# Clustered attention on one core: query and key turned together in fp32, two heads' outputs turned in one product

**Trace summary.** The page is one execution under the profiler, slowest core; times in us unless marked ns, Lnnn a source line. Parts: engine busy times, 40 slices in busy tenths (PEclk is TensorE's granted clock), DMA queues, the critical chain, the costliest instruction groups (busy, mean ns, idle before and its releaser), DMA issues.

```text
span 1014.8 us, 18284 instructions
## 1 busy us (share of the span) xinstructions
PE 997.9 (98%) x6650; PEld 920.8 (91%) x6650; DVE 610.4 (60%) x1355; ACT 445.0 (44%) x862; POOL 425.1 (42%) x349
## 2 busy tenths in 40 slices
PE   8999999999999999999999999999999999999997
PEld 7889999999988999999999889999889998899996
DVE  6788888888867455556044445554486554455543
ACT  6888888888830111113342323323343323333220
POOL 4423233232201111112456757556567765575552
PEclk9999999999999999999999999999999999999999
DMA  5232323223155555556722121121222321221201
GB/s 138 78 78 71 84 72 85 78 79 83 31 126 183 184 182 182 182 182 202 249 81 84 42 84 66 60 84 55 71 63 83 125 83 42 83 73 53 83 1 63
DMA packets 87313, 99.63 MB, mean 98 GB/s; under 512 B 18096, under 2 KB 57040, under 8 KB 87248
## 3 DMA queue, kind: packets, MB, share of 16 engines
q1 hardware_dynamic: 84960, 92.38, 30.1%
q0 software_dynamic: 2288, 6.36, 1.9%
HBM read 79.81 MB, written 6.32 MB: 85 GB/s over the span
## 4 chain that ended last, share of the span: by engine, by line
PE 93%; DVE 2%; ACT 2%; POOL 1%; issue 1%; DMA 0%; POOLq 0%; DVEq 0%
PE ps_y L1569 10%; PE ps_y L1570 10%; PE ps_y L1568 10%; PE ps_h L1595 8%; PE ps_y L1610 8%; PE ps_h L1570 7%; PE ps_h L1568 7%; PE ps_h L1569 7%; PE ps_t L1449 6%; PE ps_s L1436 4%; PE ps_o L1463 3%; PE ps_o L1464 3%; PE ps_s L1437 3%; PE ps_m L1483 2%; PE ps_m L1410 2%; PE ps_m L1396 1%
## 5 line engine op out<-in xcount | busy, mean ns | idle before, releaser
L625 POOL TENSOR_TENSOR w_lo<-w_sum,w_hi 128x1792 fp32r<-128x1792 f32 x32 | 129.8, 4078 | 62.3 <-ACT w_hi L830 62.3
L1570 PE MATMUL ps_y<-b_lo,h_hi 128*128 128x512 f32 x384 | 149.7, 390 | 0.0
L1569 PE MATMUL ps_y<-b_hi,h_lo 128*128 128x512 f32 x384 | 149.7, 390 | 0.0
L1568 PE MATMUL ps_y<-b_hi,h_hi 128*128 128x512 f32 x384 | 149.4, 389 | 0.0
L1358 DVE SCALAR_TENSOR_TENSOR Y<-ps_y,ids_all,Y 128x512 f32<-128x512 f32 x84 | 63.0, 750 | 134.9 <-PE ps_y L1570 134.9
L1568 PE MATMUL ps_h<-x_hi,w_hi 128*128 128x384 f32 x384 | 128.6, 335 | 0.0
L1570 PE MATMUL ps_h<-x_lo,w_hi 128*128 128x384 f32 x384 | 128.5, 335 | 0.0
L1569 PE MATMUL ps_h<-x_hi,w_lo 128*128 128x384 f32 x384 | 128.4, 334 | 0.0
L631 POOL TENSOR_TENSOR b_lo<-b_raw,b_hi 128x2048 fp32r<-128x2048 f32 x16 | 74.0, 4627 | 116.0 <-ACT b_hi L837 116.0
L1009 DVE TENSOR_TENSOR p_lo<-ps_t,p_hi 128x384 fp32r<-128x384 f32 x192 | 100.0, 548 | 27.1 <-ACT p_hi L750 25.6
L1000 DVE TENSOR_REDUCE neg_max<-ps_s 128x1 f32<-128x768 f32 x96 | 91.3, 951 | 14.1 <-PE ps_s L1437 13.6
(11 more groups left out here) (241 smaller groups left out, 2217.3 us busy)
## 6 DMA issues: line engine op xcount, KB each, us to landing
w_sum<-in_moe_w_dram SPq DMA_DIRECT2D x64, 256.0 KB, 3.2
b_raw<-in_moe_w_dram SPq DMA_DIRECT2D x16, 1024.0 KB, 5.2
raw_a<-in_moe_w_dram SPq DMA_DIRECT2D x8, 1024.0 KB, 5.5
raw_b<-in_moe_w_dram SPq DMA_DIRECT2D x8, 1024.0 KB, 8.0
odd_a<-in_moe_w_dram SPq DMA_DIRECT2D x8, 1024.0 KB, 6.8
odd_b<-in_moe_w_dram SPq DMA_DIRECT2D x8, 1024.0 KB, 7.8
khhT<-kqT SPq DMA_DIRECT2D x32, 192.0 KB, 3.2
raw_k<-in_k_dram SPq DMA_DIRECT2D x16, 192.0 KB, 2.4
```

What stands on the lines that cost most here:

```text
L625: g.tensor_tensor(w_lo[t][:], w_sum[t][:, 1:8], w_hi[t][:].bitcast(F32), ALU.subtract).then_inc(wlo_done[t], 1)
L1568: t_.matmul(dst, w_hi, x_hi, start=first, stop=False)
L1569: t_.matmul(dst, w_lo, x_hi, start=False, stop=False)
L1570: return t_.matmul(dst, w_hi, x_lo, start=False, stop=last)
```

**Old kernel.**

| what | value |
|---|---|
| time, median of 3 | 1015.95 us (1015.28 to 1016.54) |
| the profiled execution: its time / its span | 1016.57 us / 1014.8 us |
| PE busy | 997.9 us (98%) |
| DVE, ACT, POOL busy | 610.4, 445.0, 425.1 us |
| attention (scores to the last output) | about 16 to 292 us of the span |
| mean granted clock of PE | 0.998 |
| splitting 128x384 of v on POOL, high part (L552) | 829 ns |
| `khhT<-kqT` DMA, from issue to landing | 3.2 us, x32 |

**Task.**

```python
q_assign = argmax(q_n @ c_n.T); k_assign = argmax(k_n @ c_n.T)
mask = q_assign[:, :, :, None] == k_assign[:, :, None, :]
scores = where(mask, (q @ k.T) / sqrt(64), -1e9)
attn = softmax(scores)
x = attn @ v                      # (2, 8, 768, 64) -> (1536, 512)
x = moe_by_capacity(x)            # 8 experts, greedy by x @ w_gate
out = moe_by_domain_probs(x)      # 4 experts
```

**Modification.** Query and key rows are loaded side by side into one tile (key rows in columns 64 to 127), unsplit, and turned together by six fp32 transposes per head. ScalarE copies the turned pair out, scaling the query half. GpSimd then splits the turned pair into high and low parts, and twelve DMA transfers per head (six for each of two pieces) put the halves where the score products read them; before there were four. The cluster products run in fp32 on the turned pair, six with 32 columns instead of twelve, and VectorE reads them from PSUM without the sum over the parts. For all heads but the last two, the high and low halves of an output are summed by GpSimd (a DMA brings the far half over), which leaves 64 partitions per batch; the outputs of both batches are stacked, and one fp32 product with 144 columns turns both. The opening is arranged anew, the second head's one-hot rows are made later, and GpSimd's constants for the later search are made near the end of the attention.

```diff
 
         def live(at):
@@ -356,8 +360,20 @@
         def tr_bank(n, c):
 
             if is_second(n):
-                return (ps_t[:, 0, :], ps_t[:, 1, :], ps_s[1][:, 0, :])[c]
+                return (ps_t[:, 1, :], ps_s[1][:, 0, :])[c]
+            if isinstance(n, int) and n == 0:
+                return (ps_m[:], ps_t[:, 0, :])[c]
             return ps_m[:]
+
...
         def cl_bank(n):
...
             sp.dma_start(cen[:], centroids.rearrange("h c d -> (h c) d")).then_inc(small_in, 16)
-            sp.dma_start(qkv[0][0][:], q_in[0][0, 0]).then_inc(first_in[1], 16)
-            sp.dma_start(qkv[1][1][:], q_in[1][1, 0]).then_inc(second_in[0], 16)
-            sp.dma_start(qkv[0][1][:], q_in[0][1, 0]).then_inc(second_in[1], 16)
-            sp.dma_start(qkv[2][0][:], q_in[2][0, 0]).then_inc(qkv_in[0], 16)
-            sp.dma_start(qkv[2][1][:], q_in[2][1, 0]).then_inc(qkv_in[1], 16)
...
-                                 kT[b][0:D, :].bitcast(F32)).then_inc(parts_in[b], 16)
-                sp.dma_start(kcT[b][0:D, :].bitcast(F32), kT[b][D:P, :].bitcast(F32)).then_inc(parts_in[b], 16)
-
-            def query_part(h, b):
-
-                sp.wait_ge(tr_copied, 4 * (2 * h + b) + 4)
-                sp.dma_start(qcT[b][0:D, :].bitcast(F32), qT[b][0:D, :].bitcast(F32)).then_inc(parts_in[b], 16)
-
-            for a in range(2):
-                sp.dma_start(eye_gate[a * D:(a + 1) * D, :, D:XC],
+            for b in range(B):
+                for j in (1, 0):
+                    sp.dma_start(raw_qk[b][:, :, j, :], q_in[j][b, 0]).then_inc(qk_in[b], 16)
+            for b in range(B):
+                sp.dma_start(raw_v[b][:], q_in[2][b, 0]).then_inc(v_in[b], 16)
...
+            def load_head(at):
+
+                if not live(at):
+                    return
+                n, h, b = at
+                sp.wait_ge(v_split, n - 1)
+                for j in (1, 0):
+                    sp.dma_start(raw_qk[b][:, :, j, :], q_in[j][b, h]).then_inc(qk_in[b], 16)
+                sp.dma_start(raw_v[b][:], q_in[2][b, h]).then_inc(v_in[b], 16)
+
+            def parts(at):
+
+                if not live(at):
+                    return
+                n, h, b = at
+                hi, lo = qkT_hi[b], qkT_lo[b]
+                for c in range(2):
+                    cs = tr_columns(c)
+                    sp.wait_ge(qk_split, 2 * n + c + 1)
+                    for a in range(2):
+                        sp.dma_start(khhT[b][a * D:(a + 1) * D, cs].bitcast(F32),
+                                     hi[D:P, cs].bitcast(F32)).then_inc(parts_in[b], 16)
+                    for dst, src in ((qcT[b][0:D, cs], hi[0:D, cs]), (kcT[b][0:D, cs], lo[D:P, cs]),
+                                     (qT[b][0:D, cs], hi[0:D, cs]), (qT[b][D:P, cs], lo[0:D, cs])):
+                        sp.dma_start(dst.bitcast(F32), src.bitcast(F32)).then_inc(parts_in[b], 16)
+
+            def far_half(at, u):
+
+                if not live(at) or is_last(at):
+                    return
+                n, h, b = at
+                sp.wait_ge(oT_done, 2 * n + u + 1)
+                near_, far = slice(b * D, (b + 1) * D), slice((1 - b) * D, (2 - b) * D)
+                sp.dma_start(oT_far[u][near_, :], oT[u][far, :]).then_inc(far_in[u], 16)
+
+            def turn(h, b):
+
+                now, later, after = near(h, b, 0), near(h, b, 2), near(h, b + 1, 2)
...
-                g.tensor_tensor(k_rows[b][:, :, 0, :], rk[:], ones_q, ALU.mult).then_inc(pool_hi, 1)
-                pool.wait_ge(pool_hi, 3 * n - 2)
-                g.tensor_tensor(k_rows[b][:, :, 1, :], rk[:], k_rows[b][:, :, 0, :].bitcast(F32),
-                                ALU.subtract).then_inc(rows_split, 1)
-                g.tensor_tensor(q_rows[b][:, :, 0, :], rq[:], ones_q, ALU.mult).then_inc(pool_hi, 1)
-                pool.wait_ge(pool_hi, 3 * n - 1)
-                g.tensor_tensor(q_rows[b][:, :, 1, :], rq[:], q_rows[b][:, :, 0, :].bitcast(F32),
-                                ALU.subtract).then_inc(rows_split, 1)
+            def low_piece(at, c):
+
+                n, h, b = at
+                cs = tr_columns(c)
+                at_least(pool, parts_in[b], 192 * h)
+                g.tensor_tensor(qkT_lo[b][:, cs], qkT[b][:, cs], qkT_hi[b][:, cs].bitcast(F32),
+                                ALU.subtract).then_inc(qk_split, 1)
+
+            def split_piece(at, c):
+
+                n, h, b = at
+                cs = tr_columns(c)
+                tiles = [P, TR_TILES[c], P]
+                pool.wait_ge(tr_copied, 2 * n + c + 1)
+                at_least(pool, parts_in[b], 192 * h)
+                g.tensor_tensor(qkT_hi[b][:, cs].rearrange("p (a m) -> p a m", m=P),
+                                qkT[b][:, cs].rearrange("p (a m) -> p a m", m=P),
+                                spread(ones_t[:, 0:TR_TILES[c]], 2, tiles), ALU.mult).then_inc(pool_hi, 1)
+                pool.wait_ge(pool_hi, 2 * n + c - 1)
+                low_piece(at, c)
...
+            def halves_sum(at, u):
+
+                if not live(at) or is_last(at):
+                    return
+                n, h, b = at
+                rows_b = slice(b * D, (b + 1) * D)
+                if u == 0:
+                    pool.wait_ge(qk_split, 2 * n + 5)
+                else:
+                    pool.wait_ge(v_split, n + 3)
+                pool.wait_ge(far_in[u], 16 * (n + 1))
+                at_least(pool, bt_full, 2 * h + u - 1)
+                g.tensor_tensor(oT_pair[u][rows_b, :], oT[u][rows_b, :], oT_far[u][rows_b, :],
+                                ALU.add).then_inc(o_summed, 1)
+                pool.wait_ge(o_summed, 2 * n + u + 1)
+
+            def turn(h, b):
+
+                now, later = near(h, b, 0), near(h, b, 2)
+                ahead = live(later) and not is_second(later[0])
+                if ahead:
+                    split_piece(later, 0)
+                halves_sum(now, 0)
+                if ahead:
+                    split_piece(later, 1)
+                    split_values(later)
...
+            pool.wait_ge(v_split, 2)
...
+                g.tensor_copy(eye_pair[half, :, a, 0:D], spread(ident[half, half], 1, [D, H, D])).then_inc(eye_ready, 1)
+                pool.wait_ge(eye_ready, 2 * a + 1)
...
+            turn(0, 0)
+            turn(0, 1)
+            with pool.Fori(1, H - 1) as h:
+                turn(h, 0)
+                turn(h, 1)
             search_constants()
-            split_head(1, 1)
-            with pool.Fori(2, H) as h:
-                split_head(h, 0)
-                split_head(h, 1)
+            turn(H - 1, 0)
...
             def copy_tr(at, c):
                 if not live(at):
                     return
                 n, h, b = at
-                src = tr_bank(n, c)
-                act.wait_ge(tr_full, 3 * n + c + 1)
+                act.wait_ge(tr_full, 2 * n + c + 1)
                 if c == 0:
-                    at_least(act, s_full, TPB * (n - 1))
-                    s.copy(kqT[b][:, 0:4 * P], src).then_inc(tr_copied, 1)
-                elif c == 1:
-                    s.copy(kqT[b][:, 4 * P:6 * P], src[:, 0:2 * P]).then_inc(tr_copied, 1)
-                    s.mul(kqT[b][:, 6 * P:8 * P], src[:, 2 * P:4 * P], SCALE).then_inc(tr_copied, 1)
-                else:
-                    s.mul(kqT[b][:, 8 * P:12 * P], src, SCALE).then_inc(tr_copied, 1)
+                    at_least(act, cl_full, n - 1)
+                    at_least(act, qk_split, 2 * n - 2)
+                s.activation(qkT[b][:, tr_columns(c)], tr_bank(n, c)[:, 0:TR_TILES[c] * P], ACT.Identity,
+                             scale=qk_scale[:]).then_inc(tr_copied, 1)
...
                 hi_half(now, 4, 1)
                 hi_half(now, 5, 0)
                 opening = is_second(later[0])
-                if opening:
-                    copy_own_q(later)
                 exp_tile(soon, 0)
-                if not opening:
-                    copy_tr(later, 0)
                 take_oT(now, 0)
                 hi_half(now, 5, 1)
                 hi_half(soon, 0, 0)
                 if not opening:
-                    copy_tr(later, 1)
+                    copy_tr(later, 0)
                 exp_tile(soon, 1)
                 hi_half(soon, 0, 1)
                 exp_tile(soon, 2)
+                if not opening:
+                    copy_tr(later, 1)
                 hi_half(soon, 1, 0)
-                if not opening:
-                    copy_tr(later, 2)
                 hi_half(soon, 1, 1)
                 exp_tile(soon, 3)
                 hi_half(soon, 2, 0)
                 hi_half(soon, 2, 1)
                 exp_tile(soon, 4)
                 take_oT(now, 1)
-                if not opening:
-                    copy_own_q(later)
+                copy_own_q(later)
                 hi_half(soon, 3, 0)
                 copy_far_k(later)
                 hi_half(soon, 3, 1)
                 hi_half(soon, 4, 0)
...
+            def own_hits(at):
```

(123 more changed lines are left out.)

317 lines of the change are left out of this document (152 added, 165 removed).

**Predicted.** TensorE was taken to set the attention's pace (busy 39.95 us of 40). From 1016 us came off 10 (12 from shorter turns, less 2 for new waits), 3 for search constants and 2 for the opening: 1001 us, 80% range 994 to 1010.

**Effect.** Run time went up by 1.5%.

| what | before | after |
|---|---|---|
| time, median | 1016.25 us (1015.28 to 1016.96, 4 runs) | 1031.22 us (1028.74 to 1033.73, 4 runs) |
| ratio, 95% interval | | 1.0148 (1.0121 to 1.0175): slower |
| profiled execution: time / span | 1016.57 / 1014.8 us | 1031.69 / 1029.9 us |
| mean granted clock of PE | 0.998 | 0.992 |
| first scores of head 0 / of head 1 | 16.35 / 28.14 us | 17.99 / 33.08 us |

The last head's scores start 13.85 us later. Of that 1.64 arose before the first scores, 3.30 before the second head's, 1.0 up to head 4's (net of the 3 us that moving the search constants gives back there) and 7.91 in the eleven steps behind it. The steady turn, the mean of the ten steps from head 5's scores to head 15's, is the measure in most of what follows.

A forecast was written before the change was run, and what follows sets the result against it.

The forecast's parts named there:

- the twelve landings have some 4 us to spare before the next scores: Attention turns: the twelve DMA transfers of parts per head lie beside the path, with some 4 us to spare.
- The rival of the forecast: Copy, split, far half's landing, parts' landings end after scores are due: 1.5 us a turn, about 1022 us; slower 0.08.
- what leaves TensorE shortens the turn: Attention turns: work taken off TensorE shortens them until ACT and DVE bind; 0.85 us in each of 14 turns, 12 us.
- The terms of the sum: TensorE's savings per turn: row transposes 0.25, cluster products 0.5, turned outputs 0.1 at most; 0.85 us together.
- Cluster products: TensorE, each turn: twelve take 1.24 us, six in fp32 would take 0.7, which leaves 0.5 us saved.
- Turned outputs: TensorE, each turn: fewer products but twice as wide, counted as 0.1 us saved at most.
- The row transposes: TensorE, each turn: twelve take 0.9 us; six in fp32, at 0.66 for six, leave 0.25 us saved.
- New waits on the shared bank: Attention turns: new waits on the bank were allowed 2 us in all, taken off the 12 us gain.
- GpSimd's added work: Two sums a turn on GpSimd, about 7.5 us of work in all, taken to lie beside the path.
- The search constants: Around 40 to 60 us, moving GpSimd's constants ends TensorE's 1.7 us idling and the 0.91 clock; 3 us come back.
- The opening: Start of the kernel, where first scores began at 16.35 us: expected 2 us less.
- No split ahead of the transposes: Start of the kernel: the reason given for first scores coming 2 us sooner than 16.35 us.

**Why the prediction was wrong.**

The forecast was 1001 us (994 to 1010), with a chance of 0.08 for slower; the time is 1031.22 us against 1016.25, 1.5% slower (ratio 1.0148, 1.0121 to 1.0175).

**The main cause of the slowdown** is the landing of the parts, the pieces of the high and low halves of the turned query and key that twelve DMA transfers per head put where the score products read them. SyncE issues these transfers one behind the other, 0.64 us each, and the last lands as the scores that need it are due: TensorE waited 11.8 us for them from 80 to 280 us of the span. Sending the four transfers of each piece that need only the high part before the low part is made took the time to 1019.64 us, 11.6 us of the 15.0 less, and left 1.0 us of that wait. The step that failed is "the twelve landings have some 4 us to spare before the next scores": it let the transfers lie beside the path, priced the landings and not the issues, and the issues alone take 7.7 us a turn. The rival of the forecast named this chain, at 1.5 us a turn and about 1022 us. Its mechanism was right in the main: the chain was the copy, the first piece's split, the issues and the landing. The far half's landing, which it named too, was not in it. The wait was about 1.1 us a turn, and the chance of 0.08 for a slower kernel was far too small.

**The main cause of the missing gain** is the second step that failed: the premise that what leaves TensorE shortens the turn (12 us, less 2 for new waits, of the 15 forecast). TensorE was busy 34.21 us of 34.26 in two turns, and yet the kernel before, with two thirds of its turned-output products left out (0.97 us of TensorE work a turn), had turns of 17.06 us instead of 17.17. One tenth of the work removed came back as time; the rest became stops, of which 0.54 us a turn shows as idle time, most of it waiting for ScalarE's probabilities. Ten more products a turn, on the other hand, made it 17.74. So the waits through ScalarE and VectorE were nearly as long as TensorE's work. The busy share of 99.9% did not even show that TensorE had no slack: six transposes of probabilities, once a turn, took 0.96 to 1.10 us to the next product where six others took 0.57, because the second three had to wait until VectorE had emptied their bank, and the scores behind them waited again. Matmul ends are modelled, and the busy row counts such stops as work.

**The terms of the sum** came out differently, though their total was about right. Cluster products were to save 0.5 us a turn and save nothing: they take 1.26 us against 1.24. The price was read wrongly, as the 0.73 us of six matmuls in a turned output are three fp32 products, recorded as two each, so that one costs 0.24 us and not 0.12. Turned outputs were to save 0.1 and save 0.7, for three products of 144 columns take 0.75 us where three of 72 took 0.73. The row transposes were to save 0.25, and save at least that: from the first to the next product's start four take 0.36 to 0.39 us in fp32, where four took 0.30 (keys) and 0.37 (queries), and there are half as many. By the busy row the whole is 0.8 us a turn (34.21 us in two turns before, 32.60 after) against 0.85 forecast. So the forecast did not fail on the work that leaves TensorE.

**New waits on the shared bank** were put at 2 us in all; this is too small. The pairing alone, added to the kernel before with the change's places for its products and the row transposes, made the turn 0.66 us longer (17.84 against 17.18), although it takes 0.7 us of work out. In the changed kernel with its high parts sent early, on the other hand, taking the pairing back made the turn 0.58 us longer (17.94 against 17.36). So the pairing is worth that much in the change's order, and it seems that in the kernel before the places cost more than it takes out; that is argued from the two runs, not measured by itself. With every transfer of parts beyond the second head left out the changed kernel's turn was still 17.37 us. Which single place in the turn costs the most stays open: a run that moved only the row transposes and their copies reached 18.81 us, but part of that was a wait that the change doesn't have, and part a lower clock.

**GpSimd's added work** was forecast at 7.5 us a turn, which the rows of the changed kernel show (15.0 us busy in two turns). No sign of a cost by its amount shows in the steady turns: VectorE's operations there are as long as before (the write of the one-hot rows 255 ns in both), and SyncE starts the second piece's transfers straight after the first's, so that the sum between the two splits delays nothing. What counts is the first piece's split, two operations of 1.04 and 1.28 us between ScalarE's copy and the first transfer. No run left GpSimd's work out, so this rests on the traces.

**The search constants** were put at 3 us, about rightly: moved alone, they make the kernel before 2.2 and 2.9 us faster in two series (ratios 0.9976 and 0.9971), with no idling and a full clock from 40 to 60 us.

**The opening** was to be 2 us shorter. First scores came 1.64 us later and the second head's a further 3.30, with a granted clock of 0.50 between about 12 and 23 us behind stretches in which TensorE idled. "No split ahead of the transposes" was read as a shorter chain, but splits, twelve issues and landings now stand between the transposes and the scores. Delaying the gate weights' transfers changed nothing (15.36 us between the two heads' scores against 15.25), and more filler products moved the fall of the clock without a gain in time (1020.71 against 1019.64 us). Three VectorE operations of the opening are long as well, each beside a GpSimd split: 0.79 us at 10.31 and 0.82 at 11.52 where the same ones take 0.36 and 0.26 elsewhere, and 1.15 at 7.94 for half of what took 0.43 just before. How much of the 3.30 us is the clock, how much the chain and how much these was not separated.

**What to carry to other kernels.**

Before counting on work removed from the busiest engine, ask how long the ring through the others is: leave the work out once without moving anything, and see whether the stage shortens. Compare the starts of like products, too: a group that takes longer to the next start than its twin is waiting, whatever the busy row says. Price a DMA by its issue as well as its landing, on the queue that must start it, and send what is ready first. When a change has several parts, the small one that ends a visible stall (here one line moved, 0.3%) may be the only one worth keeping.

**What the runs showed of the hardware that was not expected.**

- A small VectorE operation can wait out a GpSimd one. With half the cluster products left out, a write of 128x96 took 883 ns in place of 250 to 259, from 202.26 us on, while GpSimd's split ran from 202.19 to 203.02. The Trainium skill, "SBUF — State Buffer", section "SBUF: two separate sides", describes a port pair that VectorE, with two SBUF inputs, and GpSimd lock against each other for a whole instruction; the trace agrees. In the changed kernel's opening an operation that reads PSUM beside a split kept its 0.36 us (9.92), where one with two SBUF inputs behind it took 0.79 in place of 0.36 (10.31).
- An fp32 product of 72 or of 144 columns took the same time (0.73 and 0.75 us for three, recorded as six matmuls).
- Fewer, larger transfers were worse: six of all 768 columns in a row landed 3.1 to 4.3 us after their issue, twelve smaller ones 2.0 to 2.4, and the kernel, in which all six also waited for the second split, took 1063.2 us. Loads in pieces of 256 bytes cost nothing (ratio 1.0004).
- Less TensorE work can make a turn longer: half the cluster products left out, 17.66 us against 17.17.
- A stop of TensorE of 0.4 to 0.5 us does not show in its busy row where it falls into the modelled ends of the matmuls ahead of it (0.96 to 1.10 us for six transposes, 0.57 elsewhere, in a row that reads 99.9% busy). The starts show it.
